# A chunked recurrence with a mixture-of-experts tail: TensorE's loop entered two passes sooner on zeroed buffers, the router fold moved behind it, transposes cut to the live features

### What is the reference?

```python
for t in range(S):                       # r, k, v, w, a, b: (4, 8, 768, 40)
    y[:, :, t] = np.einsum('bhd,bhde->bhe', rt, state)
    Sa = np.einsum('bhde,bhe->bhd', state, at)
    state_decay = state * wt[:, :, None, :] - np.einsum('bhd,bhe->bhde', Sa, bt)
    state = state_decay + np.einsum('bhd,bhe->bhde', vt, kt)
x = y as (4, 768, 320)
h = np.maximum(x @ w_in, 0.0)            # (320, 1024), then two halves u, v
v_s = np.einsum('ts,bsd->btd', w_spatial, normalized(v)) + b_spatial[None, :, None]
x = (u * v_s) @ w_out                    # (512, 320)
# per token: expert e = argmax(x @ w_gate), or the previous token's, by sigmoid(x @ w_local)
out[b, s] = p[e] * (np.maximum(x[b, s] @ w1[e], 0.0) @ w2[e])
```

### What does the change do?

Four things are changed. The written-out part ahead of the loop is gone: TensorE enters the loop at once and runs its whole body 25 instead of 23 times, the first two passes on buffers that VectorE and GpSimd set to zero beforehand and with semaphores counted up ahead. The fold moves behind the loop, between the last `turn_vu` and `scores_r`, and its weights are loaded later. The transposes of the state and of the keys take 104 instead of 128 features, and the copies out of them 40 instead of 64 columns of each half. In `scores_a` the two operands trade places and the result is laid out so that one sign mask serves all rows; a second copy of v in token order (`vo`, 160 KB a chunk) is loaded for `own_part`, and GpSimd adds the unit matrix in one instruction on 128 partitions instead of four on 32. The host pads w, a, k and b of the first chunks; the memsets of those buffers are gone.

```diff
+LEAD = 2
+CLEARED_V = 7
+CONSTANTS = 26
...
-        kb_next, kb_tok = sb("kb_next", 2, 8, 2, HALF), sb("kb_tok", 8, 2, HALF)
-        xa, xf = sb("xa", 2, 4, 2, CH), sb("xf", 2, 4, 2, CH)
...
+        kb_end, kb_next = sb("kb_end", 8, 2, 2, CH), sb("kb_next", 2, 8, 2, HD)
+        xa = sb("xa", 4, 2, 2, CH)
...
+        kb_tok, vu = sb("kb_tok", 8, 2, HD), sb("vu", 2, 4, 2, HALF)
...
+        first, level_1, turned_state, values_in, level_2, scored, state_in = (
+            room[:, lo:hi] for lo, hi in zip(edges, edges[1:]))
...
-                sp.wait_ge(s_zero, 5)
+                def load_own(c):
+                    sp.dma_start(v_own.rearrange("p n j e -> p (n j e)"), vod[c]).then_inc(ld_own, 16)
+
                 load_w(0)
-                sp.wait_ge(s_zero, 7)
                 load_kb(0)
                 load_a(0)
                 load_w(1)
                 load_v(0)
...
-                sp.wait_ge(s_zero, 9)
-                halves(cols(raw_r), rd, 0, ld_r)
-                halves(cols(raw_rg), rgd, 0, ld_rg)
                 for c in steps:
                     x, z = c + 1, c + 3
+                    if c == -2:
+                        sp.wait_ge(own_f, LEAD - 1)
+                        load_own(0)
...
+                    if c == -1:
+                        sp.wait_ge(gr_f, LEAD)
+                        halves(cols(raw_rg), rgd, 0, ld_rg)
+                        sp.wait_ge(rv_f, LEAD)
+                        halves(cols(raw_r), rd, 0, ld_r)
...
+                pool.memset(level_1, 0.0).then_inc(cleared_g, 1)
+                pool.sem_inc(init_d, LEAD - 1)
+                pool.memset(turned_state, 0.0).then_inc(cleared_g, 1)
                 identity(nc, pool, ident[:, :], s_const)
+                pool.memset(level_2, 0.0).then_inc(cleared_g, 1)
+                pool.memset(state_in, 0.0).then_inc(cleared_g, 1)
...
-                        pool.wait_ge(xa_d, y + 1)
+                            pool.wait_ge(faded_d, x + LEAD)
+                        pool.wait_ge(xf_d, y + 1)
                         if y >= 1:
-                            pool.wait_ge(sum_d[1], y)
-                        for q in range(4):
-                            one = slice(q * CH, (q + 1) * CH)
-                            pool.tensor_tensor(qi[one, 1], xa[one, q % 2].rearrange("p n j t -> p (n j) t"),
-                                               unit[one, None, :].broadcast_to([CH, 8, CH]), ALU.add).then_inc(init_d, 1)
+                            pool.wait_ge(sum_d[1], y + LEAD - 1)
+                        pool.tensor_tensor(qi[:, 1], xf[:, :, :, 0, :].rearrange("p n j t -> p (n j) t"),
+                                           unit[:, None, :].broadcast_to([P, 8, CH]), ALU.add).then_inc(init_d, 1)
...
-                def turn_state(t):
-                    pe.wait_ge(y_d, t.after)
-                    turn(B, lambda m: faded[:, m].rearrange("p n e -> p (n e)"), fT_f)
-
-                def level(t, l):
-                    if l == 0:
-                        pe.wait_ge(xf_d, t.later)
-                        if not t.fixed or t.after >= 1:
-                            pe.wait_ge(sum_d[4], t.after)
+                def turn_features(bank, kept, src, done):
+                    for m in range(8):
+                        mm = pe.transpose(bank[0:kept, m // 4, m % 4 * P:m % 4 * P + LIVE], src(m), ident[0:LIVE, 0:LIVE])
+                    mm.then_inc(done, 1)
+
+                def turn_state(now):
+                    pe.wait_ge(y_d, now)
+                    turn_features(B, LIVE, lambda m: faded[0:LIVE, m].rearrange("p n e -> p (n e)")[:, 0:LIVE], fT_f)
+
+                def level(now, l):
+                    if l == 1:
+                        pe.wait_ge(cleared_g, 1)
+                        pe.wait_ge(flip_d[0], now)
+                        pe.wait_ge(init_d, now)
                     else:
-                        pe.wait_ge(flip_d[l - 1], t.after)
-                        if l == 1:
-                            pe.wait_ge(init_d, t.after4)
-                        else:
-                            pe.wait_ge(sum_d[l - 1], t.after)
+                        pe.wait_ge(sum_d[l - 1 if l else ROUNDS - 1], now)
...
-                            mm = pe.matmul(E[q, 0, i, :], xf[q, o, n, j, :], xa[q, o, n, j, :], start=True, stop=True)
+                            mm = pe.matmul(E[q, 0, i, :], xa[q, n, j, 0, :], xf[q, n, j, 0, :], start=True, stop=True)
...
+                def turn_kb(now):
+                    pe.wait_ge(kbe_d, now)
+                    turn_features(A, P, lambda m: kb_end[0:LIVE, m].rearrange("p n k t -> p (n k t)"), kT_f)
+
+                def own_part(now):
+                    for j, n, mp, o in blocks():
+                        q, i = quad(2 * mp + o), 2 * n + j
+                        mm = pe.matmul(G[q, i * HD:(i + 1) * HD], xf[q, n, j, 1, :], v_own[q, n, j, :],
+                                       start=True, stop=True)
+                    mm.then_inc(own_f, 1)
...
-                        mm = pe.matmul(D[rows(mp), j, m * CH:(m + 1) * CH], kb_end[rows(j), m, mp, :, :],
-                                       a_end[rows(j), m, mp, :], start=True, stop=True)
+                        solve_first = kb_end[rows(j), m, mp, ::-1, :] if o else kb_end[rows(j), m, mp, :, :]
+                        mm = pe.matmul(D[quad(2 * mp + o), j, 2 * n * CH:2 * (n + 1) * CH], a_end[rows(j), m, mp, :],
+                                       solve_first, start=True, stop=True)
                     mm.then_inc(sc_f, 1)
...
-                gated.fold(pe, woutT, wgl, G[:, :].rearrange("p (d n) -> p d n", n=P), folded)
-                pe.wait_ge(s_const, CONSTANTS)
-                t = counts(-2)
-                turn_kb(t)
-                scores_a(t)
-                level(t, 0)
-                pe.wait_ge(fold_d, 1)
-                pe.wait_ge(s_zero, ZEROED)
-                t = counts(-1)
-                level(t, 1)
-                own_part(t)
-                level(t, 2)
-                turn_kb(t)
-                level(t, 3)
-                scores_a(t)
-                level(t, 4)
-                level(t, 0)
-                pe.sem_inc(rh_f, 1)
-                pe.sem_inc(fT_f, 1)
-                pe.wait_ge(kn_d, 2)
-                with pe.Fori(0, CHUNKS - 1) as c:
-                    t = counts(c)
-                    unknowns(t)
-                    level(t, 1)
-                    outputs_state(t)
-                    growth(t)
-                    turn_vu(t)
-                    level(t, 2)
-                    own_part(t)
-                    scores_r(t)
-                    level(t, 3)
-                    turn_kb(t)
-                    scores_a(t)
-                    level(t, 4)
-                    outputs(t)
-                    right_state(t)
-                    level(t, 0)
-                    turn_state(t)
-                t = counts(CHUNKS - 1)
-                unknowns(t)
-                outputs_state(t)
+                pe.wait_ge(cleared_v, 2)
+                with nc.Fori(1, CHUNKS + LEAD, engines=[pe.engine], head_slot={pe.engine: 0}) as now:
+                    unknowns(now)
+                    level(now, 1)
+                    outputs_state(now)
+                    growth(now)
+                    turn_vu(now)
+                    level(now, 2)
+                    own_part(now)
+                    scores_r(now)
+                    level(now, 3)
+                    turn_kb(now)
+                    scores_a(now)
+                    level(now, 4)
+                    outputs(now)
+                    right_state(now)
+                    level(now, 0)
+                    turn_state(now)
+                now = CHUNKS + LEAD
+                unknowns(now)
+                outputs_state(now)
                 pe.wait_ge(own_d, CHUNKS)
                 pe.wait_ge(gated.loaded, 16 * gated.transfers)
                 gated.values(pe, 0, 0)
-                pe.wait_ge(vu_done, t.now2)
-                turn_vu(t)
-                scores_r(t)
+                pe.wait_ge(vu_done, now)
+                turn_vu(now)
+                gated.fold(pe, woutT, wgl, A[:, 1].rearrange("p (d n) -> p d n", n=P), folded)
+                scores_r(now)
 
...
+                pe.wait_ge(fold_d, 1)
...
-                gated.load_out(act, woutT, wgl)
-                gated.copy_fold(act, G[:, :].rearrange("p (d n) -> p d n", n=P), folded, fold_d)
+                    drain((powers[:, l - 1] if l else qi[:, 0])[:, :, kept], E[:, 0, :, kept], round_f[l], x + (LEAD if l else 1), q_d[l])
+
+                act.sem_inc(solve_d, LEAD)
+                act.sem_inc(fT_d, LEAD)
+                act.sem_inc(vu_d_done, LEAD)
...
-                    if c == 1:
-                        act.wait_ge(s_zero, ZEROED)
+                    if c == 0:
+                        gated.load_out(act, woutT, wgl)
...
-                        drain(turned(fadedT), B[:, :, :], fT_f, c + 1, fT_d)
```

(139 more changed lines are left out.)

171 lines of the change are left out of this document (81 added, 90 removed).

### Where does the old version spend its time?

One profiled execution on the slowest core, in us unless ns is written; L12 is line 12 of the kernel. 1 busy time (PEld: TensorE's weight loads), 2 busy tenths in 40 slices (PEclk: granted clock), 3 DMA queues, 4 the chain that ended last, 5 costly groups with the idle time before them and its releaser, 6 DMA issues.

```text
span 980.8 us, 51970 instructions
## 1 busy us (share of the span) xinstructions
PE 939.0 (96%) x23581; PEld 726.1 (74%) x23582; DVE 445.4 (45%) x966; ACT 271.5 (28%) x527; POOL 294.4 (30%) x297
## 2 busy tenths in 40 slices
PE   4789999999999999999999999999999999999995
PEld 3678999999999995455555555557888888888884
DVE  6446777787777853223233233252452322222220
ACT  1224444544444442202202202202222212122120
POOL 4535676666766650000020020020062111111101
PEclk9779999999999999999999999999999999999998
DMA  5216443333434321960110110048221101011000
GB/s 149 64 46 217 141 129 95 111 118 103 129 92 126 100 71 32 295 201 0 49 41 1 48 41 0 3 146 294 83 95 55 42 33 35 23 28 36 25 29 3
DMA packets 57704, 81.63 MB, mean 83 GB/s; under 512 B 22274, under 2 KB 37454, under 8 KB 57648
## 3 DMA queue, kind: packets, MB, share of 16 engines
q1 hardware_dynamic: 33536, 58.87, 19.1%
q10 hardware_dynamic: 21088, 13.32, 5.2%
q0 software_dynamic: 3024, 8.72, 2.4%
HBM read 68.04 MB, written 14.45 MB: 84 GB/s over the span
## 4 chain that ended last, share of the span: by engine, by line
PE 93%; DMA 2%; issue 2%; DVE 1%; ACTq 0%; POOL 0%; ACT 0%; SPq 0%; POOLq 0%; DVEq 0%
PE ps_D L1494 14%; PE ps_D L224 12%; PE ps_G L1476 6%; PE ps_E L1476 6%; PE ps_B L236 5%; PE ps_E L960 4%; PE ps_B L188 3%; PE ps_G L1483 3%; PE ps_D L1045 3%; PE ps_A L933 3%; PE ps_D L996 3%; PE ps_G L188 3%; PE ps_E L958 3%; PE ps_D L933 2%; PE ps_B L933 2%; PE ps_E L188 2%
## 5 line engine op out<-in xcount | busy, mean ns | idle before, releaser
L1494 PE MATMUL ps_D<-room,hT 128*128 x496 | 139.2, 434 | 0.8 <-issue 0.8
L224 PE MATMUL ps_D<-room 128*128 128x384 f32 x384 | 126.7, 489 | 0.6 <-DVE room L291 0.6
L1494 PEld LDWEIGHTS ps_D<-room,hT 128*128 128x128 f32 x496 | 91.8, 190 | 36.0 <-issue 1.3
L1437 POOL DMA_INDIRECT out<-y,token x31 | 35.5, 1147 | 258.3 <-DVE y L1601 224.8
L224 PEld LDWEIGHTS ps_D<-room 128*128 128x128 f32 x384 | 72.1, 190 | 51.5 <-issue 1.6
L550 POOL DMA_INDIRECT sorted_rows<-rows,slot x24 | 23.9, 995 | 277.5 <-DVE slot L542 271.4
L897 POOL TENSOR_TENSOR room<-room 32x256 f32<-32x256 f32 x96 | 69.4, 723 | 115.9 <-DVE room L1326 110.5
L1537 ACT ACTIVATE hT<-ps_G 128x512 f32<-128x512 f32 x31 | 18.5, 597 | 217.4 <-PE ps_E L1483 211.3
L1601 DVE TENSOR_SCALAR y<-ps_D,x_in 128x320 f32<-128x320 f32 x31 | 17.0, 550 | 126.7 <-PE ps_D L1494 118.3
L1584 DVE COPY w_own<-room 128x1024 f32 x62 | 44.8, 727 | 63.2 <-PE ps_G L1476 32.7
L291 DVE TENSOR_TENSOR room<-ps_D,room 128x384 f32<-128x384 f32 x32 | 17.8, 557 | 113.2 <-PE ps_D L224 108.2
(11 more groups left out here) (226 smaller groups left out, 1654.9 us busy)
## 6 DMA issues: line engine op xcount, KB each, us to landing
room<-in_moe_w SPq DMA_DIRECT2D x8, 1280.0 KB, 13.3
room<-in_moe_w SPq DMA_DIRECT2D x8, 1024.0 KB, 9.9
room<-in_kb SPq DMA_DIRECT2D x48, 160.0 KB
room<-in_vt SPq DMA_DIRECT2D x24, 320.0 KB, 3.1
x_in<-sorted_rows ACTq DMA_DIRECT2D x27, 161.0 KB, 2.3
room<-in_w SPq DMA_DIRECT2D x48, 82.7 KB
room<-in_a SPq DMA_DIRECT2D x48, 80.0 KB
room<-in_r SPq DMA_DIRECT2D x48, 80.0 KB
```

What stands on the lines that cost most here:

```text
L224: mm = pe.matmul(self.vs_bank[n % 2][:, 0:TH], self.v[:, s, d * P:(d + 1) * P], self.wspT[:, s, t * TH:(t + 1) * TH], start=(s == 0), stop ...
L1494: mm = pe.matmul(self.ps_y, side.hT[:, u % 2, f, :], self.weights.w2[:, bass.ds(e, 1), f, :], start=(f == 0), stop=(f == self.NF - 1))
```

### How fast was the old version?

| What | Value |
| --- | --- |
| median of 3 executions | 980.49 us (979.25 to 983.39) |
| the profiled execution's own time | 982.51 us |
| its span in the profile | 980.8 us |
| PE (TensorE matmul) busy | 939.0 us, 96% |
| DVE (VectorE) busy | 445.4 us, 45% |
| ACT (ScalarE) busy | 271.5 us, 28% |
| POOL (GpSimd) busy | 294.4 us, 30% |
| share of PE in the chain of work that ended last | 93% |

### What happened to the run time?

The edit saved 1.3% of the run time.

| | before | changed |
| --- | --- | --- |
| median | 981.06 us (4 runs, 979.25 to 983.39) | 968.3 us (4 runs, 967.23 to 969.44) |
| ratio, 95% interval | | 0.987 (0.9854 to 0.9886) |
| span of the profiled execution | 980.8 us | 967.1 us |
| PE / DVE / ACT / POOL busy, us | 939.0 / 445.4 / 271.5 / 294.4 | 938.5 / 434.6 / 250.3 / 243.8 |

The account below looks back on a forecast made before the run. TensorE was taken to bound the kernel through the recurrence. Start 10 plus passes 9 minus tail 1.8 gave about 17 to 18 us less than 980.5, so 963 us, 8 times in 10 between 953 and 973.

Parts of the forecast that it names:

- the start: Before the first real passes: the costly 27 us pass runs on zeros, first real one ends near 58; about 10 us saved.
- the tail: Behind the loop: the moved fold costs about 3 us, 1.21 us of it fills a wait; 1.8 us lost.
- The first pass costs 27 us by waits for instructions and half pace, and would cost the same on zeros: Loop entry: the 27 us pass, against a steady 13.74, is spent on zeros after about 2 us of memsets, ending near 29.
- The second pass takes 14 to 17 us, the first real one ends near 58: 10 us saved at the start: Loop's second zero pass and first real pass: 14 to 17 us, then an end near 58; about 10 us saved.
- Sixteen transposes a pass save 24 ns each, 9 us in all: Recurrence passes: transposes at 104 of 128 features, pace following width, save 0.38 us a pass, 9 us over 24 passes.
- the exchanged operands come out even: Scores in each pass: sixty-four moving columns for sixty-four stationary ones should neither gain nor lose time.
- That VectorE, busy 31 of 40 us, has room: Recurrence passes: VectorE, busy 31 of 40 us, was claimed to have room for the shorter pass.
- The fold costs 3 us, 1.2 of it in a wait: 1.8 us lost: Tail behind the loop: fold about 3 us instead of 5.97 at half pace, 1.21 us filling a wait; 1.8 us lost.
- The rival, no gain at 981 us: Start and transposes: slow zero passes, fixed-part transposes, 2 us saved against 3 us of fold; chance 0.06 within 0.5%.

### Why the time fell by 13 us, and why not by 18

The gain has two causes. First, TensorE, which sets the end, makes the loop's expensive first run on zeros, at a time when it would otherwise wait for the fold's weights and for the data of chunk 0. In the kernel before the first pass that did real work took 26.95 us; in the changed kernel it took 18.73, and it began only 1.2 us later. With the fold and its loads alone put back in front of the loop, so that the loop was entered at 22.04 instead of 2.85 us, the kernel took 978.07 us, ratio 0.9956 against 0.987 for the changed kernel: 8.4 of the 12.8 us were gone. Second, each pass is 0.57 us shorter (13.74 to 13.17), worth 12.5 us over 22 passes.

In the two profiled executions, whose spans differ by 13.7 us, the sum is this: 7.0 us saved up to the second real pass (12.8 without the wait behind the fold's loads), 8.9 us saved in the 22 passes behind it (12.5 without the net loss to late loads), 3.3 us lost in the tail, 1.1 us saved in the gated block and the experts. The 8.4 us above are no further term of this sum: they are 12.5 us at the start, less 3.45 in the tail and some 0.8 in the passes.

The forecast was 17 to 18 us less, 963 us. The direction and the range (953 to 973 us) held, and so did the reason given for the gain at the start; most of the miss of 5 us is the start (7.0 saved instead of 10) and the tail (3.3 lost instead of 1.8).

1. *The first pass costs 27 us by waits for instructions and half pace, and would cost the same on zeros.* Right. It took 26.2 us from 2.85 us on, and 24.3 us when entered at 22.04, with 6.3 and 6.0 us of "issue" against 6.7 in the kernel before. That these are waits for instructions is read from where they stand: in the changed kernel six places in the body, from one to the next 127 or 128 matmuls (each with a weight load of its own), four of them again when the loop was entered at 22.04, and none in a steady pass. The Trainium skill, "Runtime: NRT & Kernel Launch", section "Instruction fetch mechanics", has the sequencer fetch the program in blocks of 256 instructions while it executes; the trace agrees: 127 or 128 matmuls and as many weight loads make some 256.

2. *The second pass takes 14 to 17 us, the first real one ends near 58: 10 us saved at the start.* The second pass on zeros took 13.5 us, a little less than forecast, and the first real one began at 42.52. It then lasted 18.7 us instead of some 13.5, and the second real one began at 61.25: 7.0 us saved, not 10. This term failed because I looked at what the moved fold does to TensorE and not at what its ten loads do to the engine that issues them. ScalarE issued them in a row for 5.5 us in that pass and so was late with a copy; TensorE waited 2.87 us and then worked at half pace for some 6 us (granted clock 0.50 from 51 to 57.5 us). With these loads issued one a pass the kernel took 964.18 us, 5.6 us less, and the second real pass began at 55.52, 12.8 us sooner than in the kernel before.

3. *Sixteen transposes a pass save 24 ns each, 9 us in all; the exchanged operands come out even.* The sum was met by luck: 22 passes took 8.9 us less, but as 12.5 us earned and 3.6 us lost, and of what was earned the narrow transposes gave less than half, net of what VectorE took back. Eight narrow transposes take 0.17 us less, 21 ns each; that step was near. But with the transposes alone made wide again the pass grew only to 13.39 us and the kernel by 4.8 us, since with narrow ones VectorE, busy with a scan, held back the last squaring level and took back 0.12 of the 0.34 us; with the scan moved behind, that distance fell from 1.04 to 0.92 us. The exchanged operands weren't even: 0.92 instead of 1.06 us where nothing else held them. That counted only while the transposes were wide; in the changed kernel the scores cost 1.04. The unknowns cost 0.08 less and the outputs from the state 0.11 less. That VectorE, busy 31 of 40 us, has room was the wrong test: a share of busy time says nothing of where in the pass its work stands.

4. *Not in the prediction: the big load.* In the kernel before, TensorE waited 0.47 us for `vt` and 0.38 us for `rg`, both within 15 us of the issue of the 2304 KB load of the mixing weights. In the changed kernel it waited 4.05 us behind that load and again fell to half pace (granted clock 0.50 from 80 to 84.5 us). The change also moved the wait for `rg` from TensorE's product to ScalarE, ahead of its copy of the turned state, which that product needs; so `rg` has less time to land. It also landed later: 7.2 us after its issue, where in the kernel before it was used 4.6 us after. Which part of the change made it late (the added 160 KB of `vo` a chunk, the shorter pass) no run separates. Cut in six and issued a pass at a time, on top of the spread fold loads, the kernel took 958.8 us, 5.4 us less, and from the first real pass on four passes took 13.17 us each. Since the kernel before lost time to late loads too, the net loss within the 22 passes is 3.6 us of the 12.5 that they earned.

5. *The fold costs 3 us, 1.2 of it in a wait: 1.8 us lost.* The fold took 3.40 us, but the tail became 3.3 us longer. From the transposes to the scores it was 4.26 us instead of 2.29 (+2.0, near the forecast); the rest came behind the fold, where the scores and the next four matmuls took 1.6 us longer. With the fold back in front these two groups took 1.18 and 1.99 us again instead of 1.66 and 3.06, and the tail was 34.77 us. The granted clock was 1.00 from 364 to 368 us, during the fold, and 0.57 from 368 to 372, between the two levels of 1.2 and 2.4 GHz; what TensorE had done before it fell was 24 matmuls of 9 columns, with no gap. The Trainium skill, "TensorE: Matmul & The Clock Gate", Part 1, says that "the default state is throttled, and activity releases the throttle"; the trace agrees behind the waits of 2.87 and 4.05 us in the first passes, where the granted clock was 0.50; behind the fold the clock fell though TensorE had not been idle.

6. *The rival, no gain at 981 us.* It wanted both zero passes at half pace (29 and 22 us) and transposes paced by a fixed part. The first took 26.2 us, the second 13.5, and the transposes followed their width, so both conditions failed.

One rival was not run: the fold moved, but the written-out start kept. In the kernel before, GpSimd's product that the first transposes read ended at 13.5 us, and the fold at 18.54, so without the fold that start could have begun at most 5 us sooner; that is an estimate. The first real pass would still have been the first run through the body, at some 27 us if it cost what it cost before, and just there the changed kernel won its 8.2 us.

What stays open: why the unknowns cost 0.75 instead of 0.83 and the outputs from the state 0.65 instead of 0.76 us in the variants of the changed kernel, and the last 1.1 us in the gated block and the experts, which no run isolated.

### What carries over to other kernels?

Where one engine sets the end and a repeated body costs twice as much the first time, let it run that body on harmless data while it would wait anyway; the gain is the wait that is filled, so first move away whatever it waited for. When work moves, move its loads in thought as well: ten transfers issued in a row by an engine that also feeds the critical one cost 5.6 us here, and one large transfer ahead of small urgent ones cost 5.4. And after shortening the critical engine, read the order of the others inside a pass rather than their busy share; a change in VectorE's order that freed 0.12 us a pass delayed a load in another queue and cost 7.8 us.

### What did the runs show that was not expected?

- A wait of 2.87 us cost TensorE about twice that: the 64 matmuls behind it took 1.93 us where they take 1.14 at the full clock, and removing the wait saved 5.6 us.
- The waits in the first run through a loop body stood 127 or 128 matmuls apart, and four of the six stood at the same matmuls when TensorE entered the loop at 22.04 instead of 2.85 us.
- A short stretch of 24 matmuls with 9 columns each was followed by slower ones without any idle time: four 128x512 matmuls took 3.06 instead of 1.98 us.
- 64 matmuls with 64 stationary and 32 moving columns cost 1.06 us from start to start, with 32 stationary and 64 moving ones 0.92.
- `rg`, two transfers of 80 KB, landed within 2.7 us of its issue in a steady pass (issued 223.49, used 226.23), and after 7.2 us behind the 2304 KB load (issued 72.30, used 79.53).
